# A gated recurrence and a two-layer network: VectorE's copies of the accumulators ahead of a low half, long roundings behind the copies of a bank, last tiles by output block

## The diff under test

Four edits. (1) VectorE, window j = 1: `evacuate_even` stands ahead of `g_low(w - 1, H22)`, and the second `forget_tile` goes from the start of j = 1 to the start of j = 2. (2) ACT, j = 5: `odd_high` (one tile) and `even_high` (two tiles) change places, so the long one stands behind `copy_u3` and `g_high(w, H11)`. (3) ACT, j = 7: the pair of terms 3 and 4 is rounded by two instructions, one ahead of `copy_u3`, one behind `g_high(w, H11)`. (4) The end: TensorE sums the last window's four tiles for output block 0 and then for block 1; both engines copy and SP stores each block by itself.

```diff
@@ SP @@
+            def store_last(n):
+                q = SPANS - 1
+                cols, at = width(q), first_token(q)
+                for t in range(2):
+                    sp.wait_ge(result_ready[t], q + n + 1)
+                sp.dma_start(out[0, q % BATCH, :, n, at:at + 2 * cols], result[:, n, 0:2 * cols]).then_inc(stored, 16)
...
-            for q in range(SPANS - 3, SPANS):
+            for q in range(SPANS - 3, SPANS - 1):
                 store(q)
-            sp.wait_ge(stored, 16 * SPANS)
+            for n in range(KT):
+                store_last(n)
+            sp.wait_ge(stored, 16 * (SPANS - 1 + KT))
@@ ACT @@
-            def t_high(n):
-                cols = width(0)
-                act.wait_ge(t_ready[n], 1)
-                nc.scalar.copy(terms_hi[0][:, T1 + n, 0:cols], t_term(n, cols)).then_inc(t_terms_hi_ready[n // 2], 1)
+            def t_high(q, n):
+                cols = width(q)
+                act.wait_ge(t_ready[n], q + 1)
+                nc.scalar.copy(terms_hi[q % 2][:, T1 + n, 0:cols],
+                               t_term(n, cols)).then_inc(t_terms_hi_ready[n // 2], 1)
...
+            def evacuate_last_odd(n):
+                cols = width(SPANS - 1)
+                act.wait_ge(last_done[1], n + 1)
+                if n == 0:
+                    act.wait_ge(stored, 16 * (SPANS - 1))
+                nc.scalar.copy(result[:, n, 1:2 * cols:2], acc[:, 1, n, 0:cols]).then_inc(result_ready[1], 1)
...
                     if j == 5:
                         if q == 0:
                             act.wait_ge(w_in_lo_ready, 2)
-                        even_high(q + 1)
+                        odd_high(q + 1)
...
                     if j == 7:
                         if q == 0:
                             act.wait_ge(w_in_lo_ready, 6)
-                        t_pair_high(q + 1, 1)
+                        t_high(q + 1, 2)
                 copy_u3(w)
                 g_high(w, H11)
                 if more:
                     if j == 0:
                         sigmoid(q + 1, 1)
                     if j == 5:
-                        odd_high(q + 1)
+                        even_high(q + 1)
+                    if j == 7:
+                        t_high(q + 1, 3)
...
-            evacuate_odd(SPANS - 1)
+            for n in range(KT):
+                evacuate_last_odd(n)
@@ DVE @@
+            def evacuate_last_even(n):
+                cols = width(SPANS - 1)
+                dve.wait_ge(last_done[0], n + 1)
+                if n == 0:
+                    dve.wait_ge(stored, 16 * (SPANS - 1))
+                nc.vector.tensor_copy(result[:, n, 0:2 * cols:2], acc[:, 0, n, 0:cols]).then_inc(result_ready[0], 1)
...
                 if more:
-                    if j == 1:
+                    if j == 2:
                         forget_tile(q + 1, 1)
...
                 if w:
                     add_h12(w - 1)
                     activated_chain(w - 1)
-                    g_low(w - 1, H22)
                 if j == 1 and q:
                     evacuate_even(q - 1)
+                if w:
+                    g_low(w - 1, H22)
                 activated_added(w, H11)
...
-            evacuate_even(SPANS - 1)
+            for n in range(KT):
+                evacuate_last_even(n)
@@ PE @@
-            second_h11(last, 0)
-            second_h11(last, 1)
-            second_h22(last)
-            second_h21(last)
-            second_h12(last)
+
+            for n in range(KT):
+                for t in (H11, H22, H21, H12):
+                    pe.wait_ge(g_lo_ready[t], last + 1)
+                    done = second(last, t, n, False, t in (H21, H12))
+                    if t in (H21, H12):
+                        done.then_inc(last_done[TOKEN[t]], 1)
```

More of the change, by code:

```diff
@@ L135, in recurrence_then_ffn @@
         used = [sem(f"used{t}") for t in range(4)]
+        last_done = [sem(f"last_done{t}") for t in range(2)]
         result_ready = [sem(f"result_ready{t}") for t in range(2)]
@@ L370, in _ @@
             for n in (1, 0, 2, 3):
-                t_high(n)
+                t_high(0, n)
             in_high(1)
```

## The program it belongs to

```python
sig = 1.0 / (1.0 + np.exp(-f_logit))
f = lower_bound + (1.0 - lower_bound) * sig
for t in range(S):                      # a recurrence along the tokens
    h = f[:, t] * h + (1.0 - f[:, t]) * x[:, t]
    y[:, t] = h
hid = y.reshape(B * S, D) @ w_in        # 256 -> 2048
g = np.where(hid >= 1, hid, np.where(hid <= -1, 0.0, (hid + 1) ** 2 / 4))
out = g @ w_out                         # 2048 -> 256
```

## Where the time went without the edit

| what | value |
|---|---|
| median of 3 runs | 1039.22 us (1038.31 to 1039.79) |
| the profiled execution's own time | 1038.57 us |
| its span in the profile | 1036.8 us |
| mean granted TensorE clock | 0.988 of full speed |
| busy: PE, PEld, DVE, ACT | 1005.5, 818.4, 885.4, 885.0 us |
| DMA | 42.38 MB, mean 41 GB/s |

### Profiler output for the unedited kernel

The page is one execution under the profiler, slowest core; times in us unless marked ns, Lnnn a source line. Parts: engine busy times, 40 slices in busy tenths (PEclk is TensorE's granted clock), DMA queues, the critical chain, the costliest instruction groups (busy, mean ns, idle before and its releaser), DMA issues.

```text
span 1036.8 us, 12950 instructions
## 1 busy us (share of the span) xinstructions
PE 1005.5 (97%) x4376; PEld 818.4 (79%) x4376; DVE 885.4 (85%) x1326; ACT 885.0 (85%) x1550; POOL 0.2 (0%) x4
## 2 busy tenths in 40 slices
PE   7798999999999999999999999999999999999997
PEld 3677878878878878878887887887887887888886
DVE  7898888898988898888888889888889888888775
ACT  5788888988988998898888898898899889888885
POOL 0000000000000000000000000000000000000000
PEclk8799999999999999999999999999999999999999
DMA  6200210210210120020021021011012002000100
GB/s 208 92 21 0 82 39 1 82 41 1 60 63 1 41 82 1 21 88 15 1 82 41 0 82 42 1 56 67 1 42 82 0 15 83 21 1 1 41 1 38
DMA packets 13266, 42.38 MB, mean 41 GB/s; under 512 B 1424, under 2 KB 2448, under 8 KB 13200
## 3 DMA queue, kind: packets, MB, share of 16 engines
q1 hardware_dynamic: 13056, 41.55, 11.8%
q10 hardware_dynamic: 144, 0.00, 0.0%
HBM read 29.10 MB, written 12.45 MB: 40 GB/s over the span
## 4 chain that ended last, share of the span: by engine, by line
PE 79%; DVE 10%; ACT 5%; issue 3%; DMA 1%; SPq 0%; DVEq 0%; ACTq 0%
PE acc L654 14%; PE acc L656 14%; PE acc L655 14%; PE chain L654 7%; PE chain L655 7%; PE chain L656 7%; PE cross L654 3%; PE cross L656 3%; PE cross L655 3%; DVE h L506 2%; PE side L654 2%; PE side L655 2%; PE side L656 2%; DVE g L527 2%; ACT g L281 1%
## 5 line engine op out<-in xcount | busy, mean ns | idle before, releaser
L654 PE MATMUL acc<-g_hi,w_out_lo 128*128 128x512 f32 (+1 forms) x768 | 299.0, 389 | 7.6 <-DVE result L549 7.6
L655 PE MATMUL acc<-g_lo,w_out_hi 128*128 128x512 f32 (+1 forms) x768 | 298.3, 388 | 0.0
L656 PE MATMUL acc<-g_hi,w_out_hi 128*128 128x512 f32 (+1 forms) x768 | 298.2, 388 | 0.0
L302 ACT CAST g_hi<-g 128x512 fp32r<-128x512 f32 (+1 forms) x384 | 235.7, 614 | 40.9 <-DVE g L527 34.7
L539 DVE TENSOR_TENSOR g_lo<-g,g_hi 128x512 fp32r<-128x512 f32 (+1 forms) x384 | 261.9, 682 | 9.5 <-ACT g_hi L302 0.5
L295 ACT ACTIVATE g<-g 128x512 f32<-128x512 f32 (+1 forms) x384 | 240.6, 627 | 3.1
L527 DVE SCALAR_TENSOR_TENSOR g<-g,h 128x512 f32<-128x512 f32 (+1 forms) x288 | 196.5, 682 | 44.8 <-ACT g L295 42.6
L281 ACT ACTIVATE g<-h 128x512 f32<-128x512 f32 (+1 forms) x288 | 177.5, 628 | 48.5 <-DVE h L506 45.7
L506 DVE TENSOR_TENSOR h<-part,cross 128x512 f32<-128x512 f32 (+1 forms) x192 | 130.4, 679 | 70.5 <-ACT part L276 69.2
L654 PEld LDWEIGHTS acc<-g_hi,w_out_lo 128*128 128x128 f32 x768 | 144.7, 188 | 40.0 <-issue 11.5
L656 PEld LDWEIGHTS acc<-g_hi,w_out_hi 128*128 128x128 f32 x768 | 144.7, 188 | 28.9
(11 more groups left out here) (54 smaller groups left out, 927.6 us busy)
## 6 DMA issues: line engine op xcount, KB each, us to landing
y<-x_chunks SPq DMA_DIRECT2D x20, 512.0 KB, 4.1
gate<-f_logit_chunks SPq DMA_DIRECT2D x20, 512.0 KB, 4.1
out_chunks<-result SPq DMA_DIRECT2D x10, 1024.0 KB, 4.3
w_in_f<-w_in_pairs SPq DMA_DIRECT2D x8, 256.0 KB, 6.4
w_out_f<-w_out_pairs SPq DMA_DIRECT2D x8, 256.0 KB, 4.4
out_chunks<-result SPq DMA_DIRECT2D x2, 960.0 KB, 5.1
gate<-f_logit_chunks SPq DMA_DIRECT2D x4, 240.0 KB, 4.4
y<-x_chunks SPq DMA_DIRECT2D x4, 240.0 KB, 4.7
```

Source lines behind the costliest of these rows:

```text
L302: nc.scalar.copy(g_hi[:, t, 0:cols], g[:, t, 0:cols]).then_inc(g_hi_ready[t], 1)
L654: nc.tensor.matmul(dst, w_lo, v_hi, start=start, stop=False, skip_group_check=more)
L655: nc.tensor.matmul(dst, w_hi, v_lo, start=False, stop=False, skip_group_check=more)
L656: return nc.tensor.matmul(dst, w_hi, v_hi, start=False, stop=stop, skip_group_check=more)
```

## Expected

TensorE, busy 1005.5 of 1036.8 us, was taken as the bound, its largest steady wait being for VectorE's copy. Gains of 9.9 + 2.2 + 0.9 + 0.5 + 1.7 = 15.2 us gave 1039.2 - 15.2 = 1024.0 us, range 1021.8 to 1029.5.

## Timing with the edit

Faster: a run takes 1.6% less time than it did.

The changed kernel takes 1022.41 us (median of 5 runs, 1022.10 to 1022.77) against 1039.11 us for the kernel before (5 runs, 1038.02 to 1039.79). The ratio is 0.9843, 95% interval 0.9831 to 0.9854. The medians lie 16.7 us apart, the ratio makes it 16.3; the forecast was 15.2 us less, 1024.0. The profiled execution took 1022.77 us, its span is 1021.0 us. The kernel before ran again beside each group of experiments, with medians of 1038.19 to 1038.74 us, so a few tenths between kernels of different groups say nothing; there the profiles decide.

A forecast was written before the change was run, and what follows sets the result against it.

The forecast's parts named there:

- Reading the bound: TensorE's ten waits for VectorE's copy, window j = 1 of spans 1 to 10: 7.6 us idle, some 0.24 more each.
- Part 1: VectorE, window j = 1: the copy of the even accumulators comes 1.32 us sooner and TensorE's waits go; 9.9 us gained.
- Part 2: ScalarE, j = 5: copy_u3 ends sooner, so p4's wait goes in spans 1 to 9; 2.2 us gained.
- Part 3: ScalarE, j = 7: splitting the pair's rounding removes TensorE's delay there; 0.9 us gained, between 0 and 1.2.
- Part 4: The tail: copy by block gains 0.44 us, the halved last store 1.25; together 1.7, between 0.5 and 1.8.
- Span 0: copy_u3 at j = 7 comes 0.45 us sooner, 0.5 gained; the forget tile's move at j = 1 counted 0.
- A: Waits come back at VectorE's forget tile in window 2 or scans in window 4; 1027.9 or 1030.1 us; chance 0.18.
- B: VectorE's copy is held by its wait for H21, the ten waits stay; 5.3 us won, 1033.9; chance 0.05.
- D: More gain: span 0 keeps the 0.7 us of its j = 1, shorter waits shrink; below 1021.8; chance 0.05.
- C: Slower: window 2's sums come too late for p5 and p7 in ten spans; 18.6 us cost, 1042.6; chance 0.02.
- PE chain waited for ACT part: Sign of a right forecast: this line in the list of TensorE's waits shrinks; no size given.

The follow-up runs named there:

- Experiment 1: Kernel before plus both VectorE edits: 1028.06 us; only the forget tile moved: 1031.02; only the copy put ahead of H22's low half: 1032.81.
- experiment 4: Changed kernel plus memsets on VectorE behind the moved forget tile in window 2, spans 1 to 10: two 1022.28 us, four 1027.09.
- experiment 5: Changed kernel with the old tail (sums by tile, one copy per engine, one store): 1024.34 us; with only TensorE's old order of sums: 1022.77.
- order edit: Kernel before with VectorE's copy ahead of H22's low half, forget tile left in window 1: 1032.81 us.
- experiment 6: Changed kernel with the weight sums of pairs 2 to 7 on GpSimd instead of VectorE: 1018.90 us.
- experiment 2: Kernel before plus the ScalarE edits of j = 5 and j = 7: 1032.85 us; plus the split rounding at j = 7 alone: 1035.34.

## Afterwards

### Why the prediction was right, point by point

- **Reading the bound** was right: the ten waits for VectorE's copy cost their idle time and about 0.24 more each. Experiment 1 takes the moved durations out of them, 0.72 and 0.60, within 0.06 in each span.
- **Part 1** was put at 9.9 us and gave 10.0 (experiment 1) in window 1. The two checks by rows came out as said: 0.82 us to spare at the copy (0.69 forecast), 1.08 us of cover at p7 (1.1 forecast), and experiment 4 showed that this cover is real by using it up.
- **Part 2**: 2.2 forecast, 2.5 measured (0.26 to 0.29 in each of nine spans), and 0.2 more in window 6, for which there was no term and whose cause stays open. **Part 3**: 0.9 and 0.9. Its cover held: the waits of window 7 are gone, and ScalarE's busy time rose only from 885.0 to 885.2 us. The price of splitting the pair was worked out from rows of other instructions; those of the pair itself are 1.05 us for both terms and 0.62 for one, so 0.19 more by durations, but from start to start it is twice 0.52 against 0.96, 0.08 more (span 1 with the ScalarE edits alone), inside the forecast's 0.04 to 0.12. The Trainium skill's Read-Write Bubble (Advanced Engine Details and Errata) agrees: it puts a latency between instructions, and two copies of 480 columns take 2 x 0.58 us in the changed kernel's tail against 1.00 for both at once. It cost nothing where the first of them lies beside matmuls.
- **The parts were added up as if independent**, which was a fault in the working, though not in the sum: ScalarE's edits alone are worth 5.9 us, not 3.6, as their lead reaches the copy in window 1; with part 1 in place that lead finds no wait to shorten (10.03 and 1.51 give 10.06). It would have shown had only one of them been changed.
- **Part 4** was mis-sized: 1.7 forecast, 2.0 measured. The copy was right (0.4), and the last low half came 0.15 us ahead of the 10th matmul (0.17 forecast), with no wait. The store was put at 1.25, half of the time of data; it is 1.6, since a smaller store is also issued and started sooner (experiment 5). The Trainium skill's fixed cost of about 2.0 us beside the bytes (DMA: Bandwidth & Descriptors, Anatomy of one DMA) is given there for DMAs that GpSimd issues, while SP issues these stores; taken over all the same, it would give 1.13. Here what is left beside the data is 4.2 - 2.5 = 1.7 us for 960 KB and 2.6 - 1.26 = 1.3 for 480 KB, so it isn't the same for both sizes, and the measurement decides.
- **Span 0**: 0.5 forecast, 0.44 in the profile. One piece of it is firm: window 7 is 0.41 to 0.43 us shorter in the three kernels of the table that split the rounding there, and at most 0.01 in the three that don't. That the other windows sum to nothing is luck. The order edit changes no instruction in span 0, yet with it alone the span is 0.76 us longer; over all the kernels but that of experiment 6 its length lies between 96.4 and 97.9 us. For the forget tile the forecast had the way right and the size wrong: in the table's three kernels that move it, window 1 is 2.0 us shorter (0.72 forecast) and window 2 is 1.6 to 1.7 longer. Whether the whole gains by it stays open: 97.17, 97.93 and 97.52 us with it in window 1, but 96.65 and 96.95 too. Span 0 is also where the granted clock leaves 1.00: it is 0.52 to 0.63 in window 0, 0.67 to 0.91 in window 1, and 0.88 in window 5 of some kernels where it is 1.00 in others; in spans 1 to 10 it is 1.00 in all. How much of the scatter comes from that isn't shown.
- **The rivals.** A (waits come back) and B (no earlier copy) are out by the zeros of windows 2 to 4 and the 10 us of window 1; D by the 0.44 us of span 0 and the time, which is not below 1021.8. C is out by the cover: the forget tile left 1.08 us of it at p7, and experiment 4 shows that TensorE begins to wait only when that is used up.
- **The signs.** The copy comes 1.48 us sooner behind the span's p1 (14.28 instead of 15.76; the forecast's 1.3 and the 0.17 of experiment 2), a full span lasts 81.60 us (81.7), the last store moves data for 1.26 us and is issued 0.42 sooner behind the last matmul. One sign failed: "PE chain waited for ACT part" did not shrink. Its three lines sum to 10.4 us before (4.8, 3.9 and 1.7) and to 10.7 in the changed kernel (5.4, 3.8 and 1.5). The line of copy_u3, before:

```profile
PE chain L654 <- ACT part L276: 1.7, 3, 0.9
```

All three of its waits lie in span 0. The delays of parts 2 and 3 in spans 1 to 10 were never in the list: a matmul that starts 0.14 us late, as p4 does in window 5 (0.37 us behind the one ahead of it instead of 0.23), still starts before the modelled end of the one ahead of it, so no idle time shows. They had to be read from the distance between starts, as the prediction did, and the sign should have been put in that way too.
- **The sum.** By windows the profile gives 16.1 us against 15.2: 0.2 more in part 1, 0.3 in part 2, 0.2 in window 6 and 0.3 in the tail, 0.1 less in span 0. The mechanism of each part was the forecast one; what is left of the difference is within the spread of the medians.

### What to carry to other kernels

Where a saturated engine waits at one point of a period, subtract the durations moved out from ahead of what it waits for, and check with two rows, of the waiting and of the late engine, how much room the new place has; here both numbers held to 0.13 us or better. Don't add up the gains of edits that shorten the same wait, and look for an edit's lead a window and more further on. A delay that is over before the modelled end of the matmul ahead doesn't stand in the list of waits; the lengths of equal periods show it. The last store here shrank by more than its data when it was halved, with the first half out of its way.

### What was not expected

- A lead of 0.3 us on ScalarE in window 7 is still 0.17 us on VectorE a window and a half later, at engines with 13 to 15% of idle time.
- Each stop of TensorE at a granted clock of 1.00 costs 0.07 to 0.11 us more at the matmul behind the one that waited, whatever it waited for. Where the clock was at its lower level it costs more: in the kernel before, in span 0, that matmul starts 0.54 us behind (27.81 to 28.35, clock 0.50) where the next one is 0.40 behind.
- The first product of the program started between 16.69 and 17.47 us in the profiles of these kernels, with the same instructions ahead of it: 0.8 us of scatter that no edit here touches.
